# Value products of a head spread anew over its five query tiles, and five scatters sent in three groups

### Which function is being tuned?

```python
# B=2, H=8, S=1152, D=64 (16 heads in all); N=1152, DM=512, E=8 experts, F=1024, capacity 288
q_pool = q.reshape(B, H, S // 2, 2, D).mean(axis=3)          # 576 query rows per head
attn = softmax(q_pool @ k.T / sqrt(D))                       # 576 x 1152 per head
x = (attn @ v), heads side by side                           # 1152 rows x 512
e = argmax(x @ w_gate)                                       # each row goes to one expert
disp[e, count] = x[i]                                        # scattered to slots, 288 per expert
x = gate * (relu(disp @ w1[e]) @ w2[e]), rows back in place
out = sum over e of P[:, e] * (relu(x @ w1[e]) @ w2[e])      # P from eight row and column norms
```

### Which lines change?

The table `BESIDE` says which of the 18 steps of a value product go into which slot. The counts for slots 0 to 4 go from 8, 10, 5, 6, 7 to 9, 9, 8, 3, 7. The early scatters, five behind the split of head 12, become two behind that of head 12, two behind that of head 13 and one behind that of head 14; the split of each head from 13 on waits, ahead of its fourth operation, until the scatters issued so far have landed. Before, only that of head 13 did, for all five.

```diff
-                if g == SCATTER0 + 1:
-                    pool.wait_ge(scattered, 16 * QT)
+                if g > SCATTER0:
+                    pool.wait_ge(scattered, 16 * min(QT, 2 * (g - SCATTER0)))
...
-            def scatter_rows(b):
+            def scatter_rows(b, a, z):
                 pool.wait_ge(idx_done, 2 * b + 1)
                 pool.wait_ge(x_done, NH * (b + 1))
-                for t in range(QT):
+                for t in range(a, z):
...
                 split_head(g)
-                if g == SCATTER0:
+                if SCATTER0 <= g < SCATTER0 + 3:
                     pool.wait_ge(zeroed, 32)
-                    scatter_rows(0)
+                    scatter_rows(0, 2 * (g - SCATTER0), min(QT, 2 * (g - SCATTER0) + 2))
...
-            scatter_rows(1)
+            scatter_rows(1, 0, QT)
...
-            BESIDE = {0: (None, (0, 8)), 1: ((8, 13), (13, VSTEPS)),
-                      2: (None, (0, 5)), 3: ((5, 8), (8, 11)), 4: ((11, 14), (14, VSTEPS))}
+            BESIDE = {0: (0, 9), 1: (9, VSTEPS), 2: (0, 8), 3: (8, 11), 4: (11, VSTEPS)}
-            def beside(g, v, t, part):
-                if BESIDE[t][part] is None:
-                    return
+            def beside(g, v, t):
                 if t >= 2:
-                    values(g, v, 0, *BESIDE[t][part])
+                    values(g, v, 0, *BESIDE[t])
                 elif not is_first(g):
-                    values(g - 1, (v - 1) % 4, 1, *BESIDE[t][part])
+                    values(g - 1, (v - 1) % 4, 1, *BESIDE[t])
...
                     misc(g, v, t)
-                    beside(g, v, t, 0)
-                    beside(g, v, t, 1)
+                    beside(g, v, t)
```

### What did one profiled run look like?

The page is one execution under the profiler, slowest core; times in us unless marked ns, Lnnn a source line. Parts: engine busy times, 40 slices in busy tenths (PEclk is TensorE's granted clock), DMA queues, the critical chain, the costliest instruction groups (busy, mean ns, idle before and its releaser), DMA issues.

```text
span 1363.4 us, 21719 instructions
## 1 busy us (share of the span) xinstructions
PE 1310.1 (96%) x7814; PEld 1225.0 (90%) x7814; DVE 521.0 (38%) x1326; ACT 504.0 (37%) x1032; POOL 488.7 (36%) x405
## 2 busy tenths in 40 slices
PE   6999999959999997999999999999999999999998
PEld 6999998949999997898899999999999999999998
DVE  7999998942222221416422211122111221111211
ACT  6777777755554453212212212212212212213111
POOL 6555556338777577202302303203203203204100
PEclk9999999989999998899999999999999999999999
DMA  4722223137666545300200201201101101100001
GB/s 133 227 91 96 92 77 118 58 109 235 202 208 193 185 159 183 106 1 31 93 1 31 93 0 33 90 0 62 62 0 62 62 0 62 62 0 0 0 0 69
DMA packets 60861, 111.95 MB, mean 82 GB/s; under 512 B 5215, under 2 KB 15779, under 8 KB 60808
## 3 DMA queue, kind: packets, MB, share of 16 engines
q1 hardware_dynamic: 52488, 94.63, 21.0%
q10 hardware_dynamic: 6848, 12.09, 2.8%
q0 software_dynamic: 1472, 4.54, 1.0%
HBM read 97.27 MB, written 14.16 MB: 82 GB/s over the span
## 4 chain that ended last, share of the span: by engine, by line
PE 88%; ACT 4%; DVE 3%; issue 2%; DMA 2%; POOL 1%; another core or an unknown queue 0%; DVEq 0%; POOLq 0%; SPq 0%; ACTq 0%
PE psum L1244 35%; PE psum L1257 29%; PE psum L1276 7%; PE psum L1097 5%; PE psum L1107 5%; PE psum L1122 4%; ACT acts L512 1%; PE psum L1140 1%; DMA raw<-in_moe_w_dram 1%; PE psum L1289 1%; ACT raw L519 1%; POOL wsplit L448 1%; DVE small L723 1%; ACT small L519 1%; PE psum L1232 1%
## 5 line engine op out<-in xcount | busy, mean ns | idle before, releaser
L1244 PE MATMUL psum<-acts,wsplit 128*128 128x384 f32 (+1 forms) x3072 | 517.5, 327 | 1.5 <-issue 1.5
L1244 PEld LDWEIGHTS psum<-acts,wsplit 128*128 128x128 f32 x3072 | 507.6, 189 | 3.8 <-issue 2.0
L1257 PE MATMUL psum<-wsplit,acts 128*128 128x512 f32 x1728 | 397.7, 390 | 0.0
L1257 PEld LDWEIGHTS psum<-wsplit,acts 128*128 128x128 f32 x1728 | 323.8, 188 | 66.2
L448 POOL TENSOR_TENSOR wsplit<-raw,wsplit 128x512 fp32r<-128x512 f32 x128 | 162.5, 1296 | 497.7 <-ACT wsplit L512 497.6
L626 ACT ACTIVATE acts<-psum 128x384 fp32r<-128x384 f32 (+1 forms) x256 | 120.7, 471 | 570.6 <-PE psum L1244 565.0
L932 DVE SCALAR_TENSOR_TENSOR acts<-psum,acts 128x384 fp32r<-128x384 f32 (+1 forms) x256 | 136.1, 532 | 375.8 <-ACT acts L626 375.4
L453 POOL TENSOR_TENSOR wsplit<-raw,wsplit 128x512 fp32r<-128x512 f32 x128 | 161.0, 1296 | 130.8 <-ACT wsplit L512 130.8
L512 ACT ACTIVATE wsplit<-raw 128x512 fp32r<-128x512 f32 (+1 forms) x259 | 155.7, 623 | 87.9 <-PE psum L1257 75.2
L1064 DVE SCALAR_TENSOR_TENSOR x<-psum,pr,x 128x512 f32<-128x512 f32 x63 | 47.3, 751 | 293.5 <-PE psum L1257 293.5
L512 ACT ACTIVATE acts<-psum 128x384 fp32r<-128x384 f32 (+2 forms) x282 | 116.3, 457 | 78.8 <-PE psum L1107 49.1
(11 more groups left out here) (128 smaller groups left out, 725.3 us busy)
## 6 DMA issues: line engine op xcount, KB each, us to landing
raw<-in_moe_w_dram SPq DMA_DIRECT2D x64, 1024.0 KB, 5.0
raw<-in_k_dram SPq DMA_DIRECT2D x15, 576.0 KB, 5.7
small<-in_q_dram SPq DMA_DIRECT2D x15, 576.0 KB
small<-in_v_dram SPq DMA_DIRECT2D x16, 288.0 KB, 4.2
slots_in<-zero SPq DMA_DIRECT2D x1, 4608.0 KB
small<-slots_in ACTq DMA_DIRECT2D x7, 576.0 KB, 4.8
slots_out<-small ACTq DMA_DIRECT2D x7, 576.0 KB, 6.7
out_dram<-x ACTq DMA_DIRECT2D x9, 256.0 KB, 2.4
```

Of the source, the lines that this page charges most:

```text
L1244: last = mm(psum[:, f % HBANKS, 0:w], w1s[a][:, c, f * P:(f + 1) * P], src[z][:, c, cols], start=(i == 0), stop=(i == 3 * DC - 1))
L1257: last = mm(psum[:, bank, :], hs[a][:, f, t0:t0 + P], w2s[z][:, f, :], start=(i == 0), stop=(i == 3 * FC - 1))
```

### How long did it take before?

| what | value |
|---|---|
| time, median of 3 | 1362.1 us |
| the profiled execution's own time | 1365.16 us |
| its span in the trace | 1363.4 us |
| PE busy | 1310.1 us (96%) |
| DVE, ACT, POOL busy | 521.0, 504.0, 488.7 us |
| window 220:240, PE, DVE, ACT busy | 19.66, 18.61, 15.87 us |
| window 200:220, PE, DVE, ACT busy | 17.41, 17.65, 13.97 us |
| granted clock, windows from 40 to 280 us | 1.00 |
| chain that ended last | PE 88%, ACT 4%, DVE 3% |

### What was expected?

The prediction took TensorE to bound the attention, busy 19.66 us of 20. From 1362.1 us it took 5.2 for the spread of value steps and 0.7 for the scatters, giving 1356.2 us, range 1353.2 to 1359.4.

### What happened to the run time?

Run time stayed within half a per cent, down by 0.27%.

The changed kernel takes 1359.21 us (median of 8 runs, 1358.09 to 1360.93), the kernel before 1362.51 us (8 runs, 1360.88 to 1366.41). The ratio is 0.9973, with a 95% interval of 0.9964 to 0.9983: 3.7 us less (0.27% of 1362.5), 2.3 to 4.9 by the interval. The forecast was 1356.2 us, 5.9 us less.

The account below looks back on a forecast made before the run.

Parts of the forecast that it names:

- 0.36 us a head expected: Gap of TensorE ahead of slot 3, 0.50 us a head: three more value steps in slot 2 fit, shortening slot 3 by 0.36.
- The step moved from slot 1 to slot 0 cancels out: Slots 0 and 1 of each head: moving one value step of 0.12 us between them was to change nothing in sum.
- The gap is there in every head: Wait ahead of slot 3: claimed for all 16 heads, so 16 x 0.36 = 5.8 us leave the path.
- I take 0.6 off where VectorE sets the pace: Deduction from the 5.8 us of the spread where VectorE, busy 18.61 us of 20, sets the pace: 5.2 left.
- 1.7 us lost once at the scatters, 0.7 of it back: Wait ahead of slot 3 at five scatters in a row: 2.04 us against 0.34; smaller groups were to return 0.7 us.
- What follows the attention starts when it ends: End of the attention: later work starts then, so the gain was to be carried to the kernel's end.

### Why the gain came, and why it was smaller than forecast

A head is worked through in five slots, 0 to 4, one for each tile of its queries, and the new spread gives the value steps to them as 9, 9, 8, 3, 7 in place of 8, 10, 5, 6, 7.

**The main cause of the measured gain.** Three value steps moved from slot 3 to slot 2, into a gap of TensorE ahead of slot 3, where it waited for ScalarE's exponentials. Slot 3 went from 3.92 to 3.57 us and slot 2 stayed at 3.12. With the new spread and the old scatters the kernel took 1358.69 us, ratio 0.9976, against 0.9973 of the whole change; with the new scatters and the old spread 1361.71 us, ratio 0.9999. The forecast had this right, with its size: 0.36 us a head expected, 0.35 found in that slot. But slot 1 became longer and took more than half of it back: with only these three steps moved (and the scatters in groups) a head went from 16.75 to 16.60 us and the kernel took 1361.10, ratio 0.9991 (0.9982 to 1.0000). The other half of the 0.30 us a head came from a fourth step, from slot 1 to slot 0, which the forecast had put at nothing.

**"The step moved from slot 1 to slot 0 cancels out."** This part of the forecast failed. It added 0.15 us to slot 0 and took only 0.08 off slot 1, and without it the head is longer: with 8 and 10 steps in these slots a head took 16.60 us, with 9 and 9 it took 16.45. The reason is a wait that the forecast did not have. Slot 3 got shorter by 0.35 us, so VectorE reached the next head's slot 0 earlier, while GpSimd's split of the next head's inputs, which is released in slot 2, did not move. VectorE's tiny sum over five elements now starts inside GpSimd's last operation and stands until that ends: 388 ns in the median, 168 before. The third subtraction of the rounded probabilities in slot 0 is 0.23 us later in the slot, and the last transposes of slot 1 wait for it. The longer slot 0 hides a part of that delay.

That it is this collision was shown in two ways. With the sum and the reciprocal behind it each one move of scores later, and nothing else changed, the kernel took 1355.91 us, ratio 0.9950 (0.9933 to 0.9967), and an undisturbed head 16.27. That alone would not decide it, as it also leaves VectorE one operation less to do ahead of the third subtraction. With the operations left in their place, but the sum in a form that also writes out an accumulator, it took 156 ns although GpSimd was running, and the kernel took 1353.43 us, ratio 0.9940 (0.9919 to 0.9961), with a head of 16.26. So the collision costs 0.19 us a head (16.45 less 16.26). Without it the change would have given 0.49 (16.75 less 16.26): the 0.35 of slot 3, and some 0.10, by an estimate from the slot lengths, because the longer slot 0 covers a wait that slot 1 had in the kernel before already (it took 3.61 us there, where the 3.22 of slot 0 and two steps more make 3.51; ten steps take 1.62 us and eight 1.33).

The Trainium skill, page "SBUF — State Buffer", section "Who interferes with whom", says that VectorE and GpSimd share one pair of ports, that it is taken for a whole instruction, and that a plain `tensor_scalar` can want it but not the form that also writes out its accumulator. The traces agree: the plain form ended at 116.23 where GpSimd's operation ended at 116.20, and the other form took 0.16 us inside such an operation.

**"The gap is there in every head", and "I take 0.6 off where VectorE sets the pace".** The forecast took 0.36 us from all 16 heads, 5.8 in all, and left 5.2 for the spread; by itself it measured 3.3 (1.9 to 4.6). The count of heads was too high, as the first and the last head gained nothing in slot 3 (3.16 and 3.15 us, 3.12 and 3.13). In the last head there are no scores of a next head to compute in slot 3, and the transposes behind it wait 0.23 us for the exponentials instead. The term for VectorE was there but too small. Between the traces of the two kernels heads 2 to 14 gained 2.8 us, the long wait at the scatters left out, where 13 times 0.36 are 4.7. An ordinary head fell short by 0.06 us (0.30 for 0.36). Head 9, where VectorE also works on the routing, did not gain at all (17.49 us before, 17.64 after). Head 11 did not either, apart from that long wait (17.65 with the scatters alone changed, 17.62 with both changes). Head 3 gained only 0.11 (18.21 to 18.10): two small operations of VectorE stand beside GpSimd's there in both kernels, the sum with 0.62 us and a subtraction of 128x32 elements with 1.41 before and 1.81 after.

**"1.7 us lost once at the scatters, 0.7 of it back."** This failed as well. The long wait of 2.04 us behind the five scatters stood in the only execution of before that was profiled, and it was counted as part of the kernel. With the same five scatters in a row and the new spread, that slot took 3.20 us where it had taken 4.92, and regrouping the scatters alone left the time at 0.9999 (0.9990 to 1.0008). What stopped VectorE and ScalarE in that one execution is open, and so is how often it happens; the interval leaves room for up to 1.4 us on the average. That execution took 1365.16 us, 2.65 over the median of its kernel, which should have been a warning: a loss that occurs once, in the trace of an execution well above its median, is not yet a loss of the kernel.

**Order of size.** Of the 5.9 us forecast, 3.7 (2.3 to 4.9) came, and 1359.21 us lies only 0.2 under the upper end of the range, 1359.4. The 3.7 are also not a sum of parts that held: the moved step that was to cancel out brought half of what an ordinary head gained. The 0.7 of the scatters have nothing to show for them, and the spread fell short by 1.5 to 2 us. The interval of the spread alone (1.9 to 4.6 us) lies below the 5.2 forecast for it.

**"What follows the attention starts when it ends."** This held. From the start of the last slot of head 15 to the end of the span there are 1079.7 us before and 1079.1 after, and 1077.8 to 1080.4 in the other kernels. This spread of 2.6 us from trace to trace is nearly as large as the gain of 3.7.

### What carries over to other kernels?

When work is moved to fill a gap that each round of a loop has, the rest of the round shifts against engines that are released elsewhere; look at what those engines are doing at the new moment, above all whether VectorE's operations with plain forms on SBUF now fall into GpSimd's. An operation of five elements can hold up the whole chain, and the sign of it was a longer duration of that row (median 388 ns for 168), not a wait in the list. A single event in a single trace is to be checked against the execution's own time before it enters a sum.

### What did the runs show of the hardware that was not expected?

- A VectorE operation on 128x5 elements took 0.17 us by itself and 0.37 or 0.39 us where it met a GpSimd operation, and ended 0.03 us after that operation (116.23 and 116.20; 116.69 and 116.66). In the changed kernel 12 of its 16 executions were long, the longest 0.64 us, and all 12 ended 0.02 to 0.04 us after one of GpSimd's. The trace shows it as busy, not as waiting.
- A VectorE subtraction of 128x32 elements in one head did the same: 1.81 us in the changed kernel, ended at 65.37 where GpSimd's operation ended at 65.33, and 0.19 us in the kernel with the sums later, where GpSimd's long operation began behind it (62.49 and 62.71).
- The form of that 128x5 operation that also writes out an accumulator took 149 to 160 ns in all 16 executions, twelve of them beside an operation of GpSimd, with 0.08 us more for the read of the accumulator. More instructions made the kernel faster: 1353.43 us against 1359.21 (each against its own runs of before: 0.9940, 0.9919 to 0.9961, and 0.9973, 0.9964 to 0.9983).
